# Products of ones in TensorE's waits at three places of a fused attention and mixture kernel, and one weight transfer issued one head later

### Which lines change?

A helper `idle(bank, count)` is added to TensorE's program. It issues `count` float32 products of `ones` by `ones`, 128 by 128 by 128, into the first 128 columns of a bank that nobody reads at the time, with no semaphore. It is called at thirteen places, 61 products in all: four at the start (7, 4, 6, 4), five around the token softmax (3, 2, 8, 2, 2), two around the sum of the experts (3, 2) and two ahead of the gated layer (10 after the w_in product, 8 after the first three `up`). In SyncE's program fill 6 goes from head 13 to head 14: from behind head 15's high part and ahead of head 15's bits, low part and v, to behind those.

```diff
--- before.py
+++ after.py
@@ -485,9 +485,8 @@
                 if within(m, 2):
                     sp.wait_ge(scores_ready, m * TILES + TILES)
                     place_high(m + 2, r)
-                if isinstance(m, int) and m == HEADS - 3:
+                if isinstance(m, int) and m == HEADS - 2:
                     fill(sp, 6)
-                elif isinstance(m, int) and m == HEADS - 2:
                     sp.wait_ge(scores_ready, (HEADS - 1) * TILES)
                     sp.wait_ge(high_in[1], PAIRS * 4 * DMA)
                     sp.wait_ge(low_in[1], PAIRS * 2 * DMA)
@@ -617,6 +616,11 @@
 
         @block.tensor
         def _(pe):
+            def idle(bank, count):
+
+                for _ in range(count):
+                    nc.tensor.matmul(ps[:, bank, 0:P], ones[:, :], ones[:, :], start=True, stop=True)
+
             def turn_qk(n, r, k, src):
 
                 pe.wait_ge(qk_in[r], k * 2 * DMA + 2 * DMA)
@@ -680,11 +684,15 @@
                 last.then_inc(o_back, 1)
 
             pe.wait_ge(ident_ready, 1)
+            idle(3, 7)
             turn_qk(0, 0, 0, nat)
+            idle(3, 4)
             pe.wait_ge(proj_in, 4 * DMA)
             hashes(0)
+            idle(3, 6)
             pe.wait_ge(hash_taken, 1)
             turn_qk(1, 1, 0, nat_second)
+            idle(3, 4)
             pe.wait_ge(high_in[0], 4 * DMA)
             pe.wait_ge(low_in[0], 2 * DMA)
             scores(0, 0, 0)
@@ -769,11 +777,14 @@
             for u in (NT // 2 - 2, NT // 2 - 1):
                 sum_logits(u)
 
+            idle(0, 3)
             pe.wait_ge(d_steps, 1)
             nc.tensor.transpose(ps[0:SL, 4, 0:P], d_high, ident[:, :]).then_inc(d_turned, 1)
+            idle(0, 2)
             pe.wait_ge(d_steps, 2)
             nc.tensor.matmul(ps[:, 5, 0:SL], d_top.broadcast_to([SL, P]), stack_i[0:SL, :], start=True, stop=True)\
                 .then_inc(d_spread, 1)
+            idle(0, 8)
             pe.wait_ge(d_exped, 1)
 
             for tile in range(NT):
@@ -846,11 +859,13 @@
                 if e in TURNS:
                     turn_c(TURNS.index(e))
             pe.wait_ge(ct_taken, len(TURNS))
+            idle(4, 3)
             pe.wait_ge(acc_taken, 1)
             for c in range(CH):
                 last = nc.tensor.matmul(ps[:, 6, c * SL:(c + 1) * SL], acc_sb[:, c * P:(c + 1) * P], stack_i[:, :],
                                         start=True, stop=True)
             last.then_inc(out_t_ready, 1)
+            idle(4, 2)
 
             pe.wait_ge(out_t_taken, 1)
             in_order = (0, 1, 3, 2)
@@ -864,6 +879,7 @@
                                             win_sb(c)[:, j * BANK:(j + 1) * BANK], start=(c == in_order[0]),
                                             stop=(c == in_order[-1]))
             last.then_inc(g_ready, 1)
+            idle(4, 10)
 
 
             def up(s):
@@ -879,6 +895,7 @@
             AHEAD = 3
             for s in range(AHEAD):
                 up(s)
+            idle(4, 8)
             for g in range(G):
                 for fi in range(FC):
                     s = g * FC + fi
```

### What does the profiler show before the change?

The page is one execution under the profiler, slowest core; times in us unless marked ns, Lnnn a source line. Parts: engine busy times, 40 slices in busy tenths (PEclk is TensorE's granted clock), DMA queues, the critical chain, the costliest instruction groups (busy, mean ns, idle before and its releaser), DMA issues.

```text
span 491.8 us, 8308 instructions
## 1 busy us (share of the span) xinstructions
PE 456.3 (93%) x2817; PEld 333.8 (68%) x2817; DVE 304.9 (62%) x582; ACT 227.4 (46%) x476; POOL 109.0 (22%) x194
## 2 busy tenths in 40 slices
PE   2889999999999999999699979976999999999997
PEld 1677678777777876777476634332788888888885
DVE  3467778777787777787454241014998486648661
ACT  1366667866677766678455421113634131122110
POOL 4224354443454343444211000000000000000000
PEclk9989999999999999999979979997799999999999
DMA  6446677667667667773954739999000020001002
GB/s 148 125 106 206 178 201 219 200 202 216 174 205 218 189 209 192 197 206 94 262 177 161 270 115 370 398 407 335 1 0 2 0 87 0 1 35 51 1 0 85
DMA packets 55831, 76.74 MB, mean 156 GB/s; under 512 B 29312, under 2 KB 33280, under 8 KB 55296
## 3 DMA queue, kind: packets, MB, share of 16 engines
q1 hardware_dynamic: 55808, 76.44, 50.0%
HBM read 51.45 MB, written 3.15 MB: 111 GB/s over the span
## 4 chain that ended last, share of the span: by engine, by line
PE 84%; DMA 8%; DVE 2%; SPq 2%; ACT 2%; issue 1%; ACTq 0%; DVEq 0%
PE ps L649 16%; PE ps L669 12%; PE ps L659 12%; PE ps L895 9%; PE ps L897 9%; PE ps L896 9%; DMA ring_lo<-in_moe_w 4%; DMA stack_a<-low 2%; PE ps L633 2%; PE ps L625 2%; PE ps L876 2%; PE ps L803 2%; PE ps L822 2%; PE ps L734 1%; PE ps L863 1%; SPq L433 1%
## 5 line engine op out<-in xcount | busy, mean ns | idle before, releaser
L1029 DVE TENSOR_REDUCE max_raw<-ps 128x1 f32<-128x768 f32 x96 | 91.9, 957 | 56.9 <-PE ps L649 55.8
L649 PE MATMUL ps<-stack_b,stack_a 96*128 96x384 f32 (+1 forms) x384 | 96.1, 374 | 9.4 <-DMA stack_a<-low 7.1
L916 ACT ACTIVATE arena<-ps,neg_max 128x768 f32<-128x768 f32 x96 | 86.8, 904 | 17.4 <-DVE neg_max L1032 16.0
L910 ACT COPY arena<-ps 128x384 f32<-128x384 f32 x144 | 64.6, 482 | 57.2 <-PE ps L659 57.1
L649 PEld LDWEIGHTS ps<-stack_b,stack_a 96*128 96x128 f32 (+1 forms) x384 | 65.6, 197 | 33.7 <-issue 18.7
L659 PE MATMUL ps<-ident,arena 128*128 128x128 f32 x576 | 81.3, 277 | 1.1 <-ACT arena L910 1.0
L895 PE MATMUL ps<-w_high,g_high 128*128 128x512 f32 x192 | 75.8, 395 | 2.3 <-DVE g_low L1210 2.3
L896 PE MATMUL ps<-w_low,g_high 128*128 128x512 f32 x192 | 75.7, 394 | 0.0
L897 PE MATMUL ps<-w_high,g_low 128*128 128x512 f32 x192 | 75.6, 394 | 0.0
L659 PEld LDWEIGHTS ps<-ident,arena 128*128 128x128 f32 x576 | 70.3, 143 | 5.1 <-ACT arena L916 1.4
L669 PE MATMUL ps<-arena 128*64 128x384 f32 x384 | 68.0, 491 | 0.0
(11 more groups left out here) (119 smaller groups left out, 437.1 us busy)
## 6 DMA issues: line engine op xcount, KB each, us to landing
ring_lo<-in_moe_w SPq DMA_DIRECT2D x12, 1024.0 KB, 5.5
ring_lo<-in_moe_w SPq DMA_DIRECT2D x6, 2048.0 KB, 13.7
stack_a<-high SPq DMA_DIRECT2D x32, 192.0 KB, 3.2
stack_b<-high SPq DMA_DIRECT2D x32, 192.0 KB, 3.3
arena<-in_moe_w SPq DMA_DIRECT2D x3, 2048.0 KB, 8.5
arena<-in_q SPq DMA_DIRECT2D x16, 192.0 KB, 3.1
arena<-in_k SPq DMA_DIRECT2D x16, 192.0 KB, 3.4
arena<-in_v SPq DMA_DIRECT2D x16, 192.0 KB, 2.4
```

Of the source, the lines that this page charges most:

```text
L649: last = nc.tensor.matmul(s_ps[p % 2][:, c, :], a[r][0:used, rows], b[r][0:used, cols], start=(a is stack_a1), stop=(a is stack_a2))
L910: nc.scalar.copy(probs_t[:, place(r, p), b * HALF:(b + 1) * HALF, :], ring[b].rearrange("p (a s) -> p a s", a=HALF)).then_inc(t_taken[b], 1)
L916: nc.scalar.activation(probs[:, p % 2, :].rearrange("p (c s) -> p c s", c=2), s_ps[p % 2], ACT.Exp, bias=neg_max[:, r, p:p + 1], scale=SCA ...
L1029: nc.vector.tensor_reduce(max_raw[:, r, p:p + 1], s_ps[p % 2], axis=AX.XY, op=ALU.max)\
```

### What were the times without the change?

| | us |
|---|---|
| three runs | 491.82, 492.6, 494.3 |
| median | 492.6 |
| profiled execution, its own time | 493.54 |
| its span from first to last instruction | 491.8 |
| TensorE busy (matmul) | 456.3 (93%) |
| TensorE busy (weight load) | 333.8 (68%) |
| VectorE / ScalarE / GpSimd busy | 304.9 / 227.4 / 109.0 |
| DMA moved | 76.74 MB, mean 156 GB/s |

### What did the forecast say?

TensorE, busy 93% of the span, bounds the kernel; only its idle time on the path and low-clock time can be won. Terms -6.5 - 1.4 - 1.1 - 1.7 - 1.9 - 1.4 = -14.0 gave 479 us, range 474.5 to 485.

### What happened to the run time?

Change in run time: -2.5%.

| | before | after |
|---|---|---|
| median of the runs, us | 493.3 (4 runs) | 481.17 (4 runs: 479.25 to 482.09) |
| profiled execution, time / span | 493.54 / 491.8 | 482.05 / 480.3 |
| ratio of after to before, 95% interval | | 0.9751, 0.9707 to 0.9796 |

The change saves 12.1 us, 2.5%. The forecast was 479 and 14 us; the range was 474.5 to 485.

A forecast was written before the change was run, and what follows sets the result against it.

The forecast's parts named there:

- The transfer: Fill 6 issued one head later: the DMA wait ahead of head 15's first scores goes; -6.5 us, bounds -5.0 to -7.4.
- the clock's part: Head 15, first scores to `times_v`: the clock doesn't fall, so 5.4 us instead of 6.97; -1.5.
- The price of a product: One product of ones costs as much as two transposes: 0.43 us at low clock, 0.22 at full clock.
- Overflow ahead of the slot sums: Token softmax: 8 products take 1.8 to 2.0 us where the idle time is 1.43; +0.35 us.
- The dear rival: Products don't overlap and cost 0.83 us each; 61 cost 51 us, giving 509 us; chance 0.03.
- the rival that ones don't move the clock: Products cost 0.43 us each in waits measured for less, +6.9 against -6.5: 493 us, no change; chance 0.03.
- Slot sums and w_in product: Both run at full clock: slot sums 4.48 to 2.73 us (-1.75), w_in product 5.34 to 3.64 us (-1.7).
- Gated layer: At full clock DVE sets the first steps' pace, -2.1; w_out's later landing costs +0.2; net -1.9 us.
- the open 1.7 us: Time left without products ahead of the first gated step; if the clock falls there, up to 1.7 us is gone.
- Start: Products in the first waits raise the clock for first scores, transposes and hashes; -1.4 us, worst +0.8.
- First experts: 64 instructions fall from 5.35 to 3.86 us and the weight stream's gap mostly closes; -1.1 us, bounds 0 and -1.5.
- a wait for weights that grows by what TensorE won: Sign named as showing the forecast wrong: a weight-transfer wait takes back TensorE's gain; no size or chance given.

The follow-up runs named there:

- the start alone: The kernel before with only the helper and the 21 products of ones at the start (7, 4, 6, 4); 491.09 us, ratio 0.9952.
- the second profile of the kernel after: The kernel after run again unchanged, beside three other kernels on one chip; 481.64 us, ratio 0.9748 to the kernel before.

### Why was the prediction right, and where it was not?

The forecast of 479 missed the median by 2.2 us, had the sign and the size of the whole, and had every part but one to within a microsecond. Part of the closeness is luck: in the table above the expert stage missed by 3.75 us, and the other lines together won 1.25 more than forecast.

- *The transfer* (-6.5): right in mechanism, measured 7.1 in two kernels. The wait went whole (4.9); the clock's part was 2.15 instead of 1.5, since head 15 takes 4.82 us from its first scores to `times_v` and not 5.4. One head before it is 6.02: the six transposes and the hashes that stand there besides are 1.2 us, and the forecast took off only 0.6.
- *The price of a product* (0.22 at full clock, transposes taken as the nearest row): measured 0.22. Overflow ahead of the slot sums 0.5, forecast 0.35. At the low clock it is 0.48 (7 products in 3.35 us at the start), forecast 0.43. The dear rival (0.83 each) and the rival that ones don't move the clock both fell.
- *Slot sums and w_in product*: 1.70 and 1.70, forecast 1.75 and 1.7. Here a row of the same shape at the other clock level gave the price, and it fitted to 0.05 us.
- *Gated layer* (-1.9): -2.3, of which -2.0 behind the first step, where DVE sets the pace as forecast. The clock didn't fall in the open 1.7 us.
- *Start* (-1.4): -1.9 in the profiled pair, -2.4 by the ratio of the start alone, with the three starts without ones 1.5 us apart. The clock was up by 8 us, then fell again where the forecast said that no ones stand, around the first exponentials. Six products there bring 1.7 more by the median.
- *First experts* (-1.1): the step that failed. The stage took 2.65 us more, where 1.1 less was forecast. The forecast read 217 GB/s behind fill 10 as a gap that earlier issue would close, and let the whole stage move with it. The gap closed, but the stream got no shorter: the rate dips there in every profile, whether fill 11 is issued 4.2 or 5.9 us behind fill 10, and the stretch from fill 10's issue to fill 14's landing stays at 30.2 to 32.3 us over eleven profiles. It was 1.4 longer in the profile after, for a cause that stays open. TensorE, which comes sooner, only waits longer. In that wait (4.25 us) the clock fell, which cost another 1.3. In the second profile of the kernel after the stage is 44.8 us, 2.1 over the 42.7 before, so the size varies and the sign does not. The forecast named just this as what would prove it wrong, a wait for weights that grows by what TensorE won, but gave it no rival of its own and no ones to fill it.

The Trainium skill (TensorE: Matmul & The Clock Gate, part 1) puts the ramp below 1% of a typical kernel's span, by which, as an estimate, it would cost at most 4.9 us here. The lost clock fell from 15.7 to 5.3 us, and some 6.7 us of the gain are clock (4.6 of the products, 2.1 in head 15). The measurement decides: this kernel, with its many waits, is not the typical one. Part 4 of the same page of the Trainium skill says that the full clock doesn't engage for transposes, which don't count as busy in the same way. The run with float32 transposes speaks against it: 1.00 in four stretches, and 480.6 us.

### What carries over to other kernels?

Read the clock beside the waits: a wait on the path costs its length and, where the clock falls in it, the work behind it at half speed; cheap matmuls in it can buy the second part back when they fit. Price them by a row of the same width, and check what bounds the stretch behind: where a transfer does, faster work ahead of it turns into a longer wait, which may lose the clock that was won. A window with a low transfer rate is a gap only by its share of busy engines, and closing the gap helps only if the rate then rises. A large prefetch belongs behind the small transfers that the next step waits for.

### What did the runs show of the hardware?

- Products of ones, with nobody waiting for them, raise and hold the granted clock; float32 transposes of ones do it as well (1.00 in the slot sums, first experts, w_in product and gated layer).
- The same start loses its clock at different places from one execution to the next: the start alone at 28.6 us, the kernel after at 17.1 to 17.3, and the kernel with the experts reordered nowhere. Head 14's `times_v` then begins at 229.5, 230.2 to 230.5 and 228.5, so a part of the spread between executions is this.
- In the kernel after the weight stream falls to between 279 and 350 GB/s for seven microseconds (286 to 293 us), with its engines 91% busy or more, against 383 to 438 later. A like dip is there in the kernel before, and issuing fill 11 later neither shortens nor lengthens the stream by more than two profiles of one kernel differ. Which property of these transfers makes it was not tried.
